# Attention's first four corrections summed on GpSimd, and the last bank added on VectorE

**Profile.** How to read it: one execution, slowest core, us unless ns; L and a number is a source line. 1 busy time by engine, 2 the same in 40 slices (tenths; PEclk the granted TensorE clock), 3 DMA queues, 4 the chain that set the end, 5 groups by cost and what they waited for, 6 DMA issues and landing times.

```text
span 1038.9 us, 26555 instructions
## 1 busy us (share of the span) xinstructions
PE 984.9 (95%) x10935; PEld 852.4 (82%) x10935; DVE 563.9 (54%) x1080; ACT 482.0 (46%) x991; POOL 323.7 (31%) x292
## 2 busy tenths in 40 slices
PE   4799999999999967999999999999999999999997
PEld 3699999999999855887887878878878799898996
DVE  3577777776766736634344343343446456556524
ACT  2566676666666525433343343333425344343423
POOL 4655655565566410002020020100201823122302
PEclk9699999999999997999999999999999999999999
DMA  7323322333330007101010010100105332553141
GB/s 150 68 61 83 70 62 64 83 84 84 83 70 12 18 25 243 61 6 56 1 61 0 0 61 0 60 0 0 61 1 182 122 106 78 183 182 121 67 156 46
DMA packets 132747, 74.61 MB, mean 72 GB/s; under 512 B 78712, under 2 KB 124160, under 8 KB 132640
## 3 DMA queue, kind: packets, MB, share of 16 engines
q1 hardware_dynamic: 130240, 68.35, 23.4%
q10 hardware_dynamic: 2400, 4.72, 1.2%
HBM read 58.70 MB, written 14.35 MB: 70 GB/s over the span
## 4 chain that ended last, share of the span: by engine, by line
PE 57%; ACT 2%; DVE 2%; issue 1%; DMA 1%; ACTq 0%; SPq 0%; DVEq 0%
PE m_out L1614 29%; PE m_hid L1614 26%; ACT m_x_f L1259 1%; DVE m_act_r L1486 1%; PE m_out L1636 1%; DMA m_raw<-in_moe_w_in_dram 1%; PE m_out L1646 0%; DVE m_early_weights L1507 0%; DVE m_g_lo L1489 0%; ACT m_g_hi L1242 0%; ACT m_act_r L1239 0%; ACT m_early_weights L1278 0%; ACTq L1261 0%; DVE m_early_weights L1354 0%; ACT m_early_weights L1216 0%
## 5 line engine op out<-in xcount | busy, mean ns | idle before, releaser
L1486 DVE SCALAR_TENSOR_TENSOR m_act_r<-m_act_r,m_sb_col 128x512 f32<-128x512 f32 x96 | 81.0, 844 | 137.1 <-ACT m_act_r L1239 136.9
L1188 POOL TENSOR_TENSOR m_early_weights<-m_raw,m_early_weights 128x384 fp32r<-128x384 f32 x56 | 61.3, 1100 | 200.8 <-ACT m_early_weights L1275 200.2
L1174 POOL TENSOR_TENSOR m_sq<-m_x_f 128x512 f32<-128x512 f32 x18 | 20.1, 1132 | 324.5 <-ACT m_x_f L1259 323.7
L1239 ACT ACTIVATE m_act_r<-m_hid 128x512 f32<-128x512 f32 x96 | 57.1, 595 | 134.3 <-PE m_hid L1614 134.2
L1242 ACT ACTIVATE m_g_hi<-m_act_r,m_sb_col 128x512 fp32r<-128x512 f32 x96 | 69.6, 725 | 103.1 <-DVE m_act_r L1486 103.1
L1489 DVE SCALAR_TENSOR_TENSOR m_g_lo<-m_act_r,m_sb_col,m_g_hi 128x512 fp32r<-128x512 f32 x96 | 72.2, 752 | 76.1 <-ACT m_g_hi L1242 76.1
L1614 PE MATMUL m_hid<-m_x_hi,m_early_weights 128*128 128x512 f32 x288 | 98.1, 402 | 15.2 <-DVE m_x_lo L1360 15.2
L1614 PE MATMUL m_out<-m_early_weights,m_g_hi 128*128 128x384 f32 x400 | 103.9, 341 | 4.1 <-DVE m_g_lo L1512 4.1
L583 DVE TENSOR_TENSOR a_resid_b<-a_vb,a_solve 128x384 bf16<-128x384 f32 x144 | 78.2, 552 | 54.4 <-PE a_solve L810 31.9
L1614 PE MATMUL m_hid<-m_ex_hi,m_early_weights 128*128 128x512 f32 (+1 forms) x336 | 105.6, 378 | 0.0
L1614 PE MATMUL m_out<-m_g_hi,m_early_weights 128*128 128x512 f32 x288 | 97.1, 391 | 1.1 <-DVE m_g_lo L1489 1.1
(11 more groups left out here) (222 smaller groups left out, 2385.0 us busy)
## 6 DMA issues: line engine op xcount, KB each, us to landing
m_raw<-in_moe_w_dram SPq DMA_DIRECT2D x56, 384.0 KB, 6.6
a_b_rows<-in_beta_dram SPq DMA_DIRECT2D x48, 128.0 KB, 3.2
a_k_raw<-in_k_dram SPq DMA_DIRECT2D x24, 192.0 KB, 3.1
a_q_raw<-in_q_dram SPq DMA_DIRECT2D x48, 96.0 KB, 2.7
a_v_raw<-in_v_dram SPq DMA_DIRECT2D x24, 192.0 KB, 3.7
xT_scratch<-a_y_T SPq DMA_DIRECT2D x48, 96.0 KB, 2.1
m_x_raw<-xT_scratch SPq DMA_DIRECT2D x6, 768.0 KB, 4.3
x2T_scratch<-m_x_f ACTq DMA_DIRECT2D x6, 768.0 KB, 3.5
```

The lines of the kernel that those rows point to most:

```text
L1174: nc.gpsimd.tensor_tensor(sq[:, min(k, 1), :], x2_f[:, k, :], x2_f[:, k, :], ALU.mult).then_inc(s["x2_sq"], 1)
L1188: nc.gpsimd.tensor_tensor(w1_part(1, f), w1_raw[:, :, c], f32(w1_part(0, f)), ALU.subtract).then_inc(e["w1_lo_ready"], 1)
L1239: nc.scalar.activation(act_r[:, f % RING, :], hid[f % RING][:, :], ACT.Relu).then_inc(s["relu_ready"], 1)
L1486: nc.vector.scalar_tensor_tensor(out=rr, in0=rr, scalar=sb_col[:, 0:1], in1=rr, op0=ALU.mult, op1=ALU.mult).then_inc(s["sq_ready"], 1)
```

**Old kernel.**

- median of 3 runs: 1042.12 us (1041.02 to 1043.02)
- time of the profiled execution: 1041.14 us
- its span: 1038.9 us
- TensorE busy (PE): 984.9 us, 95% of the span
- VectorE busy (DVE): 563.9 us, 54%
- ScalarE busy (ACT): 482.0 us, 46%
- GpSimd busy (POOL): 323.7 us, 31%
- PE, DVE, ACT, POOL busy from 200 to 250 us (attention): 49.80, 34.77, 33.40, 32.27 us

**Task.**

```python
def _attn_ref(q, k, v, beta) -> np.ndarray:
    B, H, S, D = q.shape
    k_n = k / (np.linalg.norm(k, axis=-1, keepdims=True) + 1e-06)
    state = np.zeros((B, H, D, D), dtype=np.float32)
    y = np.zeros_like(q)
    for t in range(S):
        kt, vt, bt = (k_n[:, :, t], v[:, :, t], beta[:, :, t, None])
        y[:, :, t] = np.einsum('bhd,bhde->bhe', q[:, :, t], state)
        v_old = np.einsum('bhde,bhd->bhe', state, kt)
        state = state + bt[:, :, :, None] * np.einsum('bhd,bhe->bhde', kt, vt - v_old)
    return y.astype(np.float32)
...
def reference(**kwargs):
    ...
    attn_out = _attn_ref(**attn_kwargs)
    B, H, S, D = attn_out.shape
    x = np.ascontiguousarray(attn_out.transpose(0, 2, 1, 3)).reshape(B * S, H * D)
    x = _moe_ref(x=x, **moe_kwargs)
    return _moe2_ref(x=x, **moe2_kwargs)
```

**Patch.** The five identity matmuls that put a unit's first five deltas back into `d_bank` become one, for the last of the five. GpSimd adds the first four deltas up into `u` in f32, in three additions for each unit; VectorE adds the bank to `u` after the last correction, where ScalarE copied the bank to `u`. GpSimd's `scaled_values` now comes after `low_part(prep, 1)`.

```diff
@@ -88,7 +88,7 @@
         by_group = dict(kx=1, kn=1, kb=1, prod_mm=2, mask_out=4, p_out=4, l_hi=1, l_lo=1, l_small=1, l_offT=1, l_diag=1,
                         p_ready=1, off_mm=1, off_out=1, small_mm=SMALL_STEPS, small_x=1, block_mm=BLOCK_STEPS,
                         large_out=LARGE_STEPS + 1, w_out=LARGE_STEPS, large_x=1, sum_mm=REFINE, rb=REFINE, d_mm=REFINE,
-                        d_out=REFINE, kv_mm=1, state=1, y_mm=1, y_out=1)
+                        d_out=DELTAS, u_sum=DELTAS - 2, u_out=1, kv_mm=1, state=1, y_mm=1, y_out=1)
         jobs_before = dict(norm_step=1, vb=2, kb=2, trans_mm=1, l_lo=1, off_out=1, large_out=1, rb=2, kv_mm=2, state=2, y_out=1)
         s = {n: sem("a_" + n) for n in once}
         sh = [{n: sem(f"a_{n}_{hf}") for n in by_half} for hf in range(2)]
@@ -285,6 +285,16 @@
                                             compare_op=ALU.is_gt, fill=0.0, base=0, pattern=[[0, H], [1, C]],
                                             channel_multiplier=-1).then_inc(sg["p_ready"][i], 1)
 
+            def sum_of_deltas(job, i, n):
+                if job:
+                    hf, c = job
+                    at = gs(HG * hf + i)
+                    gp.wait_ge(sg["d_out"][i], count("d_out", job, n + 1))
+                    if n > 1:
+                        gp.wait_ge(sg["u_sum"][i], count("u_sum", job, n - 1))
+                    nc.gpsimd.tensor_tensor(u[:, at, 0:D], delta[:, 0, at, :] if n == 1 else u[:, at, 0:D], delta[:, n, at, :],
+                                            ALU.add).then_inc(sg["u_sum"][i], 1)
+
             def unit_diagonal(job, i):
                 if job:
                     hf, c = job
@@ -302,8 +312,14 @@
                 keys_to_keep(prep, 1)
                 unit_diagonal(solve, 1)
                 square(following)
+                sum_of_deltas(solve, 0, 1)
+                low_part(prep, 1)
+                sum_of_deltas(solve, 0, 2)
                 scaled_values(prep)
-                low_part(prep, 1)
+                sum_of_deltas(solve, 0, 3)
+                sum_of_deltas(solve, 1, 1)
+                sum_of_deltas(solve, 1, 2)
+                sum_of_deltas(solve, 1, 3)
                 keys_to_transpose(following, 0)
                 keys_to_keep(prep, 0)
                 low_part(prep, 0)
@@ -383,13 +399,6 @@
                     hf, c = job
                     act.wait_ge(sg["d_mm"][i], count("d_mm", job, it + 1))
                     nc.scalar.activation(delta[:, it, gs(HG * hf + i), :], heads(d_bank(i)[:, 0:H * D], D), ACT.Copy
-                                         ).then_inc(sg["d_out"][i], 1)
-
-            def update_out(job, i):
-                if job:
-                    hf, c = job
-                    act.wait_ge(sg["d_mm"][i], count("d_mm", job, REFINE))
-                    nc.scalar.activation(u[:, gs(HG * hf + i), 0:D], heads(d_bank(i)[:, 0:H * D], D), ACT.Copy
                                          ).then_inc(sg["d_out"][i], 1)
 
             def result_out(job, i):
@@ -426,14 +435,12 @@
                 off_out(prep, 1)
                 large_out(prep, 1, 0)
                 large_out(prep, 0, 1)
-                update_out(solve, 0)
                 large_out(prep, 1, 1)
                 transposed(following, 0)
                 result_out(solve, 0)
                 delta_out(solve, 1, 4)
                 large_out(prep, 0, 2)
                 large_out(prep, 1, 2)
-                update_out(solve, 1)
                 transposed(following, 1)
                 large_out(prep, 0, 3)
                 large_out(prep, 1, 3)
@@ -582,6 +589,15 @@
                     dve.wait_ge(sg["sum_mm"][i], count("sum_mm", job, it + 1))
                     nc.vector.tensor_tensor(split(resid_b, g), split(vb, g), sum_bank(i)[:, :, :, 0:D]
                                             .rearrange("c p r d -> c r p d"), ALU.subtract).then_inc(sg["rb"][i], 1)
+
+            def update(job, i):
+                if job:
+                    hf, c = job
+                    at = gs(HG * hf + i)
+                    dve.wait_ge(sg["u_sum"][i], count("u_sum", job, DELTAS - 2))
+                    dve.wait_ge(sg["d_mm"][i], count("d_mm", job, REFINE))
+                    nc.vector.tensor_tensor(u[:, at, 0:D], u[:, at, 0:D], heads(d_bank(i)[:, 0:H * D], D), ALU.add
+                                            ).then_inc(sg["u_out"][i], 1)
 
             def new_state(job, i):
                 if job:
@@ -627,6 +643,7 @@
                 small_spread(prep, 1)
                 over_norm(following)
                 complement(prep, 0, 0)
+                update(solve, 0)
                 complement(prep, 1, 0)
                 residual(solve, 1, 4)
                 complement(prep, 0, 1)
@@ -635,6 +652,7 @@
                 residual(solve, 1, 5)
                 complement(prep, 1, 2)
                 complement(prep, 0, 2)
+                update(solve, 1)
                 residual(prep, 0, 0)
                 large_spread(prep, 0)
                 large_spread(prep, 1)
@@ -788,14 +806,13 @@
                                                 resid_b[:, g * H + h, :], start=not final, stop=True, skip_group_check=final)
                     last.then_inc(sg["d_mm"][i], 1)
 
-            def sum_of_deltas(job, i):
+            def last_delta(job, i):
                 if job:
                     hf, c = job
                     pe.wait_ge(sg["d_out"][i], count("d_out", job, DELTAS))
-                    for n in range(DELTAS):
-                        nc.tensor.matmul(d_bank(i)[:, 0:H * D], ident_h[:, :],
-                                         delta[:, n, gs(HG * hf + i), :].rearrange("c h d -> c (h d)"), start=n == 0,
-                                         stop=False, skip_group_check=True)
+                    nc.tensor.matmul(d_bank(i)[:, 0:H * D], ident_h[:, :],
+                                     delta[:, DELTAS - 1, gs(HG * hf + i), :].rearrange("c h d -> c (h d)"), start=True,
+                                     stop=False, skip_group_check=True)
 
             def gather(job, i, it):
                 if job:
@@ -825,7 +842,7 @@
                 if job:
                     hf, c = job
                     g = HG * hf + i
-                    pe.wait_ge(sg["d_out"][i], count("d_out", job, REFINE))
+                    pe.wait_ge(sg["u_out"][i], count("u_out", job, 1))
                     pe.wait_ge(sg["kn"][i], count("kn", job, 1))
                     for p in range(HP):
                         for r in range(2):
@@ -879,7 +896,7 @@
                 small_step(prep, 0, 6)
                 small_step(prep, 1, 5)
                 gather(solve, 0, 4)
-                sum_of_deltas(solve, 0)
+                last_delta(solve, 0)
                 small_step(prep, 1, 6)
                 correction(solve, 1, 3)
                 large_step(prep, 0, 0)
@@ -903,7 +920,7 @@
                 gather(solve, 1, 4)
                 across_blocks(prep, 0, 2)
                 across_blocks(prep, 1, 2)
-                sum_of_deltas(solve, 1)
+                last_delta(solve, 1)
                 large_step(prep, 1, 3)
                 correction(solve, 1, 5)
                 large_step(prep, 0, 3)
```

**After the run.** The edit cost 3.8% of the run time.

The changed kernel takes 1081.53 us (median of 4 runs, 1080.66 to 1084.19) against 1041.57 us before: 1.0383 times the time, with a 95% interval of 1.0365 to 1.0401. The forecast was 1036 us.

The account below looks back on a forecast made before the run. TensorE was taken to bound the attention; of at most 15.6 us from removed matmuls, 0.5 us for each of 12 pairs was expected, 6 us, with GpSimd's additions fitting its idle time: 1036 us, range 1029 to 1041.5 us.

Parts of the forecast that it names:

- TensorE bounds the attention, and the change takes 15.6 us from it: Attention: TensorE busy 49.80 of 50 us; four of five identity matmuls gone, 0.65 us a unit, 15.6 us at most.
- Only part of it comes back, since TensorE then waits for VectorE: Attention: the removed matmuls hid waits for VectorE's residual and complement, so only part of 0.65 us a unit is gained.
- 0.3 us for the first unit and 0.1 for the second: TensorE in the attention: gain left of 0.65 us a unit after waiting for VectorE's residual (first) and complement (second).
- 0.1 us more from the addition on VectorE: First unit's u in the attention: VectorE's addition delivers it earlier than ScalarE's queue did, worth perhaps 0.1 us.
- the forecast of 6 us: Whole attention: a gain of 0.5 us for each of 12 pairs of units, 6 us.
- GpSimd's additions cost 5 us a pair and fit into 8.37 us of idle time: GpSimd in the attention: six additions a pair at 0.83 us, against idle 5.46 us before values and 2.91 before keys.
- The last addition is tight before the keys: GpSimd in the attention: the last addition precedes keys that TensorE transposes soon after; tight but should hold.
- The strongest way to slower was additions of 1.3 us that push the keys back, 1048 us: GpSimd: additions of 1.3 us, not 0.83, delay keys and TensorE 0.5 us a pair beyond savings; slower by over 0.2%: 0.10.

Follow-up runs that it names:

- the first unit alone: Changed kernel, but only a pair's first unit changed, its three GpSimd additions placed after a wait for VectorE's first off-block product; second unit as before: 1037.68 us, ratio 0.9966.

**Why the prediction was wrong.**

The main cause of the 40 us is that GpSimd's operations were moved onto VectorE's. VectorE and GpSimd do not run side by side when VectorE's operation takes two inputs from SBUF and GpSimd's reads SBUF: whichever starts second waits until the other has ended: beside GpSimd's 2.12 us low part, a product of 0.68 us took 2.56 us. The change put GpSimd's low part, an operation of 2.1 us, ahead of the values, and so onto that product, which VectorE makes by masking a matrix and which TensorE needs next. TensorE then waited up to 1.4 us a pair of units for it. With these two lines alone swapped in the kernel before, and nothing else changed, it took 1073.3 us in place of 1041.6; the wait for the product made 15 us of this (1.25 us in each of 12 pairs), and behind it the mean granted clock of TensorE fell from 1.00 to 0.92 (60 to 360 us).

- *TensorE bounds the attention, and the change takes 15.6 us from it.* Right as a count. It was busy for 49.80 of 50 us. With the matmuls left out and nothing put in their place, the attention ended 3.4 us earlier, so little of the count comes back.
- *Only part of it comes back, since TensorE then waits for VectorE.* Right in kind: in the changed kernel TensorE waits 0.38 us for the complement behind the second unit's matmul. The forecast counted 0.3 us for the first unit and 0.1 for the second, 4.8 us for 12 pairs, and 0.1 us more from the addition on VectorE. 3.4 us were measured for the matmuls, in one execution of each kernel. Matmuls and addition together gave 11 us by the medians (1092.4 us when GpSimd's list is changed and nothing reads its sums, 1081.5 us in the changed kernel), but only 4.3 us between the two profiled executions. How well the forecast of 6 us was sized stays open.
- *GpSimd's additions cost 5 us a pair and fit into 8.37 us of idle time.* This is the step that failed. It treated GpSimd as an engine on its own, whose idle time is free, and put the cost of the additions to the other engines at nothing. The cost was looked for in GpSimd's queue; it was in what its operations did to VectorE's. The order of values and low part, which the diff changes as well, was not weighed at all, and it alone costs 32 us. With the same 72 additions placed where VectorE has few such operations, the kernel took 1040.3 us, 41 us less than the changed one. The amount of work was not the cause; its place was.
- *The last addition is tight before the keys.* In the changed kernel it hardly mattered: TensorE's weight load waited 0.16 us a pair for them. It did become the limit, at 1.7 us a pair and 1064.9 us in all, when values and low part were put back in their order with all additions between.
- *The strongest way to slower was additions of 1.3 us that push the keys back, 1048 us.* The additions did take up to 1.42 us when they met a product, and 0.91 us otherwise. But the loss came by the other engine.
- *What the forecast had no term for: the clock.* After the new waits (1.41 and 0.52 us in one pair) TensorE's granted clock fell to 0.51, 1.2 GHz, for 3 us in one pair and up to some 10 us in others, and was 0.91 in the mean from 60 to 360 us where it had been 1.00. With the wait filled with 24 idle matmuls, and the products as slow as ever, the clock stayed at 1.00 and the kernel took 1067.3 us: 14 of the 40 us were the clock.

By these runs the loss adds up so. Moving the low part costs 32 us (1073.3 us). The additions at the changed places bring that to 51 us (1092.4 us). The other engines' side gives 11 back, which leaves the 40. Cut the other way, 14 us of the 40 are the clock; TensorE's waits of 2.3 us a pair, 28 us in all, are most of the rest. How much of the 32 us is the clock was not separated.

The exclusion is what the Trainium skill's page SBUF — State Buffer says in "Who interferes with whom": a VectorE instruction with two SBUF inputs contends with a GpSimd instruction that reads SBUF, not with one that only writes. It calls the contention an exclusive lock. The traces agree. The product that started 0.11 us behind the low part ended 0.55 us after it. A GpSimd addition that started 0.04 us behind such a product took 1.42 us in place of 0.91; a memset that started 0.01 us behind one took its usual 0.74 us. VectorE's residuals, subtractions with one input in PSUM, kept their 0.55 us throughout. That page of the Trainium skill also says that copies and tensor_scalar operations can take the shared pair of ports for the whole instruction, in some of their modes. Here a copy of 16 columns took 1.28 us beside the low part, and a tensor_scalar of 16 columns 0.66 us, in place of 0.17, beside a memset.

**What to carry to other kernels.**

Before work is moved to an idle GpSimd, or its list is reordered, put its timeline beside VectorE's and see which VectorE operations with two SBUF inputs, or short copies, each GpSimd operation would meet; the price is what is left of the other operation, up to its full length (2.1 us for the low part here), not a share. A wait for VectorE's product at the head of GpSimd's operations can be worth more than an early start: one such wait made 12 us here (1037.7 us with it, 1050.0 us without), and the first unit alone with it took 1037.7 us, 0.9966 times the time before (0.9953 to 0.998). Where TensorE is the limit, look at a new wait twice: for itself, and for the clock behind it, which fell behind some waits here and not behind others.

**What the runs showed of the hardware that was not expected.**

- A copy of 128x16 on VectorE, 0.17 us alone, took 1.28 us when it met GpSimd's low part and delayed TensorE by 0.66 us. The smallest operation can be the one that matters.
- Two waits of 1.4 and 0.5 us with small matmuls of 8 and 48 columns between them were followed by 3 us at 1.2 GHz, and the like of it came behind each of eleven pairs. A wait of 1.7 us a pair elsewhere left the mean clock at 0.99, with a fall behind two pairs. Filling the wait of 1.4 us gave back 14 us in 12 pairs, 1.2 us a pair, almost as much as the wait itself.
- GpSimd's addition of 384 columns with a bf16 input took 0.91 us, against 0.83 us for its multiplication of 384 columns in f32. Operation and type both differ, so which of them makes the difference is not shown.
- A GpSimd memset of 768 columns is not held up by a VectorE product with two SBUF inputs (0.74 us), but a VectorE tensor_scalar of 16 columns is held up by such a memset (0.66 us in place of 0.17).
